# Transposing q beside k in fp32, splitting at the eviction, and assembling the score operands with on-chip transfers

### Which function is being tuned?

```python
# q, k, v: [4, 8, 576, 64] float32, f: [4, 8, 576]
def _attn_ref(q, k, v, f):
    scores = scale * np.matmul(q, k.transpose(0, 1, 3, 2))
    cum = np.cumsum(np.log(np.clip(f, 0.0001, 1.0)), axis=-1)
    decay = cum[:, :, :, None] - cum[:, :, None, :]
    scores = np.where(causal, -1000000000.0, scores + decay)
    scores = scores - np.max(scores, axis=-1, keepdims=True)
    attn = np.exp(scores)
    attn = attn / (np.sum(attn, axis=-1, keepdims=True) + 1e-09)
    return np.matmul(attn, v).astype(np.float32)

# x: attention output as [2304, 512]
_moe_ref:  (1 / (1 + exp(-(x @ w_gate))) * (x @ w_val)) @ w_out     # hidden 1536
_moe2_ref: elu(x @ w_in) @ w_out                                     # hidden 2048
```

### What does the change do?

q and k are loaded side by side, so that one fp32 transpose of a 128 x 128 tile gives q's columns in rows 0 to 63 and k's in rows 64 to 127: five transposes per head. ScalarE writes the rounded part of the result out of PSUM, and VectorE the rest. Four transfers from SBUF to SBUF, each of 64 rows of 2,304 bytes, then put the operands together: first q's hi and lo into a tile of their own, and, once those have landed, k's lo and hi into the rows where q stood. All of that is done two heads ahead instead of one, with four operand buffers instead of two. GpSimd no longer touches q and k.

```diff
-    EARLY = 7
+    EARLY = 6
...
+            def q_side(h, r):
+
+                sp.wait_ge(s_qkhi, 2 * h + 2)
+                sp.wait_ge(s_qklo, 2 * h + 2)
+                for a in range(2):
+                    sp.dma_start(qkt[a * D:(a + 1) * D, r, 2, :].bitcast(F32), qkt[0:D, r, a, :].bitcast(F32)
+                                 ).then_inc(s_qside, 16)
+
+            def k_side(h, r):
+
+                sp.wait_ge(s_qside, 32 * h + 32)
+                for a in range(2):
+                    sp.dma_start(qkt[0:D, r, a, :].bitcast(F32), qkt[D:P, r, 1 - a, :].bitcast(F32)
+                                 ).then_inc(s_kside[r % 2], 16)
...
             load_decay(0, 0)
             load_decay(1, 1)
             load_pair(1, 1, range(3))
+            for h in range(2):
+                q_side(h, h)
+                k_side(h, h)
 
             def step(s, c, i):
+                if within(s, 0, NH - 3):
+                    q_side(s + 2, (c + 2) % 4)
                 if within(s, 0, NH - 3):
                     sp.wait_ge(s_max, 5 * s + 5)
                     load_decay(s + 2, c % 2)
+                    k_side(s + 2, (c + 2) % 4)
...
-                hi(q2[:, hh, :, 0:D], raw[:, slot, 0, hh]).then_inc(s_qkhi, 1)
-                hi(k2[:, hh, :, 0:D], raw[:, slot, 1, hh]).then_inc(s_qkhi, 1)
-                hi(k2[:, hh, :, 2 * D:3 * D], raw[:, slot, 1, hh]).then_inc(s_qkhi, 1)
...
-            def qt_copy(h, r, m):
-
-                act.wait_ge(s_qt, 4 * h + m + 1)
-                if m < 3:
-                    nc.scalar.copy(qkt[:, r, m, 0:FULL * P], q_bank(m)).then_inc(s_qta, 1)
...
+            def qk_hi(h, r, m):
+
+                act.wait_ge(s_qt, 2 * h + m + 1)
+                cols = (slice(0, FULL * P), slice(FULL * P, S))[m]
+                nc.scalar.copy(qkt[:, r, 0, cols], q_bank(m)[:, 0:(FULL * P, REST)[m]]).then_inc(s_qkhi, 1)
...
+            def qk_lo(h, r, m):
+
+                dve.wait_ge(s_qkhi, 2 * h + m + 1)
+                cols = (slice(0, FULL * P), slice(FULL * P, S))[m]
+                cut_lo(qkt[:, r, 1, cols], q_bank(m)[:, 0:(FULL * P, REST)[m]], qkt[:, r, 0, cols]
+                       ).then_inc(s_qklo, 1)
...
-                if m < 3:
-                    for t in range(FULL):
-                        last = nc.tensor.transpose(dst[:, t * P:(t + 1) * P], src[m][:, t], ident_r[:, :])
+                if m == 0:
+                    for t in range(FULL):
+                        last = nc.tensor.transpose(dst[:, t * P:(t + 1) * P],
+                                                   raw_qk[:, slot, hh, t].rearrange("p a d -> p (a d)"),
+                                                   ident[:, :])
...
-                    pe.wait_ge(s_qta, 3 * s + 3)
-                    pe.wait_ge(s_qtd, s + 1)
+                    done = at_hand(pe, 32 * ((s - c % 2) // 2) + 32)
+                    pe.wait_ge(s_cast, 3)
+                    pe.wait_ge(s_kside[c % 2], done)
```

More of the change, by code:

```diff
@@ L103, in fused_kernel @@
         spare = sb("spare", [P, 1], F32)
-        with nc.sbuf_tensor("raw", [P, 2, 3, 2, QT, D], F32) as raw:
+        with nc.sbuf_tensor("raw", [P, 2 * 3 * 2 * QT * D], F32) as raw:
             pass
@@ L110, in fused_kernel @@
         xpart = [x[:, 0:NK * T].rearrange("p (k t) -> p k t", k=NK) for x in
-                 (raw[:, :, :, :, :, :].rearrange("p r a h t d -> p (r a h t d)"), late)]
+                 (raw, late)]
         at = (EARLY + 1) * 2 * UNIT1
@@ L125, in fused_kernel @@
         pt_b = [pt[:, a, KA * QA:].rearrange("p (k q) -> p k q", k=KB) for a in range(2)]
-        qkt = carve(2 * 3 * S).rearrange("p (r a s) -> p r a s", r=2, a=3)
+        qkt = carve(4 * 3 * S).rearrange("p (r a s) -> p r a s", r=4, a=3)
         v2 = carve(4 * QT * P).rearrange("p (r t n) -> p r t n", r=4, t=QT)
-        q2 = acts[:, 0:2 * QT * P].rearrange("p (r t n) -> p r t n", r=2, t=QT)
-        k2 = carve(2 * QT * 3 * D).rearrange("p (r t n) -> p r t n", r=2, t=QT)
+        raw_qk = raw[:, 0:8 * QT * D].rearrange("p (r h t a d) -> p r h t a d", r=2, h=2, t=QT, a=2)
+        raw_v = raw[:, 8 * QT * D:].rearrange("p (r h t d) -> p r h t d", r=2, h=2, t=QT)
         pflat = probs[:, :, :].rearrange("p a n -> p (a n)")
@@ L160, in p_bank @@
         def p_bank(t):
-            return ps[:, T_BANK + (0, 2, 0, 1, 2)[t], :]
+            return ps[:, T_BANK + (2, 1, 0, 1, 2)[t], :]
         def q_bank(m):
-            return ps[:, T_BANK + (0, 1, 2, 1)[m], :]
+            return ps[:, T_BANK + m, :]
         def pt_blocks(a, t):
@@ L193, in fused_kernel @@
         s_decay = [sem(f"s_decay{i}") for i in range(2)]
-        s_qkhi = sem("s_qkhi")
-        s_qlo = sem("s_qlo")
-        s_klo = sem("s_klo")
         s_vhi = sem("s_vhi")
@@ L199, in fused_kernel @@
         s_qt = sem("s_qt")
-        s_qta = sem("s_qta")
-        s_qtd = sem("s_qtd")
+        s_qkhi = sem("s_qkhi")
+        s_qklo = sem("s_qklo")
+        s_qside = sem("s_qside")
+        s_kside = [sem(f"s_kside{i}") for i in range(2)]
         s_score = sem("s_score")
@@ L325, in load_full @@
                 one = (q_d, k_d, v_d)[a][bass.ds(2 * n + hh, 1), :, :].rearrange("h s d -> (h s) d")
-                sp.dma_start(raw[:, slot, a, hh, 0:FULL, :],
-                             one[0:FULL * P, :].rearrange("(t p) d -> p t d", p=P)).then_inc(loaded, 16)
+                dst = raw_qk[:, slot, hh, 0:FULL, a, :] if a < 2 else raw_v[:, slot, hh, 0:FULL, :]
+                sp.dma_start(dst, one[0:FULL * P, :].rearrange("(t p) d -> p t d", p=P)).then_inc(loaded, 16)
             def load_rest(a, n, slot, loaded):
-                sp.dma_start(raw[0:REST, slot, a, :, FULL, :],
-                             (q_d, k_d, v_d)[a][bass.ds(2 * n, 2), FULL * P:S, :].rearrange("h p d -> p h d")
+                dst = raw_qk[0:REST, slot, :, FULL, a, :] if a < 2 else raw_v[0:REST, slot, :, FULL, :]
+                sp.dma_start(dst, (q_d, k_d, v_d)[a][bass.ds(2 * n, 2), FULL * P:S, :].rearrange("h p d -> p h d")
                              ).then_inc(loaded, 16)
+            def q_side(h, r):
[9 more added lines that the diff above has]
+                                 ).then_inc(s_kside[r % 2], 16)
             def load_pair(n, slot, arrays):
@@ L413, in step @@
                 if isinstance(s, int) and s == 0:
-                    sp.wait_ge(s_klo, 2)
+                    sp.wait_ge(s_qt, 4)
                     sp.wait_ge(s_vlo, 2)
@@ L419, in step @@
                     n = half_of(s, c, i, 1)
-                    sp.wait_ge(s_klo, s + 3)
+                    sp.wait_ge(s_qt, 2 * s + 6)
                     load_pair(n + 2, (c + 1) // 2 % 2, (0, 1))
@@ L430, in step @@
                     sp.wait_ge(s_vlo, NH - 2)
-                    sp.wait_ge(s_klo, NH - 2)
+                    sp.wait_ge(s_qt, 2 * NH - 4)
                     load_x_part(0, 1)
@@ L547, in cut_vhi @@
                     pool.wait_ge(s_pv, used)
-                hi(v2[:, c % 4, :, 0:D], raw[:, slot, 2, hh]).then_inc(s_vhi, 1)
+                hi(v2[:, c % 4, :, 0:D], raw_v[:, slot, hh]).then_inc(s_vhi, 1)
             def cut_vlo(h, n, c):
                 pool.wait_ge(s_vhi, h + 1)
-                lo(v2[:, c % 4, :, D:2 * D], raw[:, c // 2 % 2, 2, c % 2], v2[:, c % 4, :, 0:D]
+                lo(v2[:, c % 4, :, D:2 * D], raw_v[:, c // 2 % 2, c % 2], v2[:, c % 4, :, 0:D]
                    ).then_inc(s_vlo, 1)
@@ L558, in _ @@
             pool.wait_ge(s_zero, 1)
-            for part in (cut_qk, cut_vhi, cut_vlo):
+            for part in (cut_vhi, cut_vlo):
                 part(0, 0, 0)
@@ L592, in scale @@
                                             ).then_inc(s_prob, 1)
-                cut(cut_qk)
                 scale(0)
@@ L652, in output @@
                 nc.scalar.copy(xo[:, c % 2, g * QA:g * QA + n], ps[:, O_BANK + g, 0:n]).then_inc(s_o, 1)
-            for m in (0, 1, 3):
-                qt_copy(0, 0, m)
+            for h in range(2):
+                for m in range(2):
+                    qk_hi(h, h, m)
             def step(s, c, i):
@@ L662, in operand @@
                 def operand(m):
-                    if within(s, 0, NH - 2):
-                        qt_copy(s + 1, (c + 1) % 2, m)
+                    if within(s, 0, NH - 3):
+                        qk_hi(s + 2, (c + 2) % 4, m)
                     elif s == NH - 1:
-                        for kk in {0: (0,), 1: (1,), 3: (2, 3)}[m]:
-                            cut_x(0, 0, kk, [(s_qt, 4 * NH)])
+                        for kk in {0: (0, 1), 1: (2, 3)}[m]:
+                            cut_x(0, 0, kk, [])
                 def exp(t):
@@ L685, in step @@
                 exp(2)
-                operand(3)
                 turn(1)
@@ L717, in gated_unit @@
                 if X_CUT <= j < X_CUT + NK:
-                    used = [(s_klo, NH), (s_vlo, NH)] if first(t) else [(s_val, U1 * t)]
+                    used = [(s_qt, 2 * NH), (s_vlo, NH)] if first(t) else [(s_val, U1 * t)]
```

(91 more changed lines are left out.)

### What did one profiled run look like?

How to read it: one execution, slowest core, us unless ns; L and a number is a source line. 1 busy time by engine, 2 the same in 40 slices (tenths; PEclk the granted TensorE clock), 3 DMA queues, 4 the chain that set the end, 5 groups by cost and what they waited for, 6 DMA issues and landing times.

```text
span 1115.9 us, 18776 instructions
## 1 busy us (share of the span) xinstructions
PE 1099.6 (99%) x6560; PEld 1029.4 (92%) x6560; DVE 541.4 (49%) x1312; ACT 428.3 (38%) x1087; POOL 215.9 (19%) x361
## 2 busy tenths in 40 slices
PE   6999999999999999999999999999999999999998
PEld 5888888889999999999999999999999999999997
DVE  7888888896852212122122256553433334343333
ACT  5999999983212212112122121232323223232222
POOL 6677777784001001001010000000000000000000
PEclk9999999999999999999999999999999999999999
DMA  6455555566432002020020034300101010010000
GB/s 157 123 142 135 130 138 136 140 178 188 127 95 85 1 10 76 1 87 1 1 85 1 1 113 132 115 19 1 57 1 57 1 41 16 0 56 0 29 1 29
DMA packets 107741, 75.46 MB, mean 68 GB/s; under 512 B 60768, under 2 KB 93536, under 8 KB 107680
## 3 DMA queue, kind: packets, MB, share of 16 engines
q1 hardware_dynamic: 107680, 74.62, 23.6%
HBM read 55.65 MB, written 18.95 MB: 67 GB/s over the span
## 4 chain that ended last, share of the span: by engine, by line
PE 97%; DVE 1%; SPq 1%; issue 1%; ACT 0%; DMA 0%; POOL 0%; DVEq 0%
PE ps L1133 20%; PE ps L1135 19%; PE ps L1134 19%; PE ps L1205 18%; PE ps L1060 6%; PE ps L1044 5%; PE ps L998 3%; PE ps L1019 2%; PE ps L1020 2%; PE ps L1001 1%; PE ps L1021 1%; PE ps L1027 1%; PE ps L1028 1%; SPq L326 0%; PE ps L1029 0%
## 5 line engine op out<-in xcount | busy, mean ns | idle before, releaser
L1205 PE MATMUL ps<-weights,hid 128*128 128x512 f32 x864 | 213.5, 391 | 0.7 <-DVE hid L767 0.7
L1205 PEld LDWEIGHTS ps<-weights,hid 128*128 128x128 f32 x864 | 160.7, 188 | 28.9 <-DVE hid L767 1.1
L1133 PE MATMUL ps<-acts_odd,weights 128*128 128x384 f32 x480 | 161.6, 337 | 0.8 <-issue 0.8
L1134 PE MATMUL ps<-acts_odd,weights 128*128 128x384 f32 x480 | 161.5, 336 | 0.0
L1133 PE MATMUL ps<-acts,weights 128*128 128x384 f32 x480 | 161.0, 335 | 0.4 <-DVE acts L767 0.4
L1135 PE MATMUL ps<-acts_odd,weights 128*128 128x384 f32 x480 | 161.4, 336 | 0.0
L1135 PE MATMUL ps<-acts,weights 128*128 128x384 f32 x480 | 161.0, 335 | 0.0
L1134 PE MATMUL ps<-acts,weights 128*128 128x384 f32 x480 | 160.7, 335 | 0.0
L916 DVE TENSOR_TENSOR probs<-ps,probs 128x384 f32<-128x384 f32 x72 | 40.1, 557 | 245.4 <-PE ps L1135 245.4
L767 DVE TENSOR_TENSOR hid<-probs,hid 128x384 fp32r<-128x384 f32 x168 | 94.1, 560 | 97.5 <-ACT hid L727 55.7
L933 DVE TENSOR_SCALAR probs<-probs 128x384 f32<-128x384 f32 x96 | 34.5, 360 | 179.6 <-ACT probs L725 179.6
(11 more groups left out here) (88 smaller groups left out, 1864.7 us busy)
## 6 DMA issues: line engine op xcount, KB each, us to landing
late<-cum_scratch SPq DMA_DIRECT2D x32, 288.0 KB, 3.4
x_scratch<-late SPq DMA_DIRECT2D x64, 144.0 KB, 2.4
stage<-in_moe_w_out_dram SPq DMA_DIRECT2D x28, 256.0 KB, 3.4
xraw<-x_scratch SPq DMA_DIRECT2D x6, 768.0 KB, 5.4
y_scratch<-probs SPq DMA_DIRECT2D x6, 768.0 KB, 4.2
xraw<-y_scratch SPq DMA_DIRECT2D x6, 768.0 KB, 5.5
raw<-in_q_dram SPq DMA_DIRECT2D x32, 128.0 KB, 2.4
raw<-in_k_dram SPq DMA_DIRECT2D x32, 128.0 KB, 2.5
```

What stands on the lines that cost most here:

```text
L1133: nc.tensor.matmul(o, w(0), x(0), start=start, stop=False)
L1134: nc.tensor.matmul(o, w(0), x(1), start=False, stop=False)
L1205: last = nc.tensor.matmul(o, hid[:, r, a, m * P:(m + 1) * P], weights[:, at:at + DM], start=u == 0 and a + w_lo == 0, stop=u == U2 - 1 and ...
```

### How fast was the old version?

| what | value |
|---|---|
| median of the runs | 1117.82 us |
| span of the profiled execution (the lowest run was 1116.06 us) | 1115.9 us |
| TensorE busy, share of the span | 99% |
| VectorE, ScalarE, GpSimd busy, share of the span | 49%, 38%, 19% |
| VectorE, ScalarE, GpSimd busy in 60 to 100 us (attention) | 35.22, 36.70, 29.28 us of 40 |
| DMA share and rate in the same 40 us | 0.57, 137 GB/s |
| one head in attention (transposes of q and k begin at 103.17 and 110.74) | 7.57 us |

### Faster or slower?

Change in run time: +5.1%.

The changed kernel takes 1174.6 us (1172.87 to 1175.89, four runs), against 1118.2 us before: a ratio of 1.0506, 95% interval 1.0491 to 1.0522. It is slower by 56 us. One of the four runs before the change took 1198.64 us, in a slower state, and is left out of the ratio. The profiled execution's span is 1173.0 us.

The account below looks back on a forecast made before the run. The prediction took the in-order sync queue to bound attention after the change, at 8.5 us per head instead of TensorE's 7.57. Sum: 1118 + 22 (queue) + 10 - 3 (start) - 3 (last heads) = 1144 us, range 1108 to 1166.

Parts of the forecast that it names:

- The mechanism: Attention: the in-order sync queue takes over from TensorE as the limit, 8.5 us per head against today's 7.57.
- three terms of the sum: Added to 1118 us: 22 for heads 4 to 28, 10 less 3 for the start, less 3 for the last heads.
- The term for the queue: Heads 4 to 28: 17.0 us of sync queue for two heads, 24 x 0.93 = about 22 us lost.
- the start: Before head 4: first scores 10 us late behind the second pair's loads, 3 us of it regained.
- The last heads: Last four heads, after which no more loads are issued: a win of 0.8 us each, 3 us together.
- TensorE's gain: Attention: fifteen transposes (1.4 us) replaced by five fp32 ones (0.6 us), 0.8 us less TensorE per head, 25 us over 32.

### Why was the prediction right about the cause and wrong about the size?

The forecast was 1144 us (1108 to 1166), slower with a chance of 0.55. The kernel is slower, but 1174.6 us lies outside the range. The mechanism was the one forecast; three terms of the sum were wrong in size, one of them in sign too.

**The cause was named rightly.** The prediction said that the sync queue, which issues every DMA in order, might take over from TensorE. In attention the change makes the in-order sync queue the limit. Before, a head took 7.56 us and TensorE set it. After, the queue needs 18.39 us for two heads, 9.2 per head, and a head takes 9.15 us. Two kernels show it from both sides. With the loads of q, k and v left out from the third pair on, and every on-chip transfer kept, a head took 6.99 us and the kernel 1113.7 us. With each k transfer issued in two halves, the same bytes, a head took 10.55 us and the kernel 1217.2 us. DMA bandwidth is not it: with an eighth of the transferred bytes and as many issues, the DMA share was back at 0.55 and the kernel still took 1154.0 us.

**The term for the queue was too small; this is the main step that failed.** The prediction put it at 10.8 us for the old work of two heads, 3.6 for eight new issues and 2.6 for two waits, together 17.0. The eight issues took 1.18, 1.11, 1.14 and 1.10 us in pairs, 4.5 in all: 0.57 each, like the stores, where a value between the decay load (0.35) and the store (0.57) had been taken. The waits, less the decay load inside, took 1.5 us each, 3.0 in all. The rest of the 18.39 us is again 10.8. Both new terms could have been had from the rows of before: the stores already showed 0.57, and a landing of 2.4 us less an issue of 0.57 and a decay load of 0.35 is 1.48 us and not the 1.3 that the prediction wrote. With these the sum is 18.3. From head 4 to head 28 the loss is 38.1 us instead of 22; this one term is 16 of the 30.6 us missed.

**In the start, what was won back was lost again.** The prediction had the first scores 10 us late, because the first transfers stand behind the second pair's loads, and won 3 us of that back before head 4, "while the queue is not yet the limit". The first scores began at 21.60 instead of 10.27 (TensorE waited 12.36 us for the transfers), 11.3 us late, so the 10 holds. By head 2 the lag had shrunk to 8.6 us. But at head 3 it was 13.1 and at head 4 13.2 us: the third pair's loads held back head 3's q transfers until 36.23. What failed is where the limit by the queue was thought to set in: at head 3 and not at head 4. With all loads from the third pair on left out, head 4's fourth score tile (its 128x512 one) came at 50.45 instead of 43.51, 6.9 us late, which is the 7 of the prediction. This step missed by 6 us.

**The last heads did not win.** The prediction gave the last four heads 3 us; from head 28 to head 31 6.9 us were lost (28.7 against 21.7). With no more q, k and v to load, the queue has issues to spare, but the transfers queue behind two loads of 768 KB and the first weights of the gated layer. The slowest q transfer landed 6.9 us after issue, against 2.4 as a rule. With those loads issued after the last transfers, the slowest q transfer landed after 4.1 us and the three heads took 24.4 us, but the kernel still 1175.2 us, as VectorE and the next layer then waited for that input. This step missed by 10 us and had the wrong sign. The three misses add up to 32 us, of which about 1 us came back behind head 31.

**TensorE's gain was real but smaller.** The prediction had five transposes in place of fifteen save 0.8 us per head. With the transfers left out a head took 6.99 us, 0.58 less than before, and the kernel 1103.2 us. The fifteen old ones took 1.40 us, as forecast; the five new ones took 0.75 us (118.06 to 118.81 in the timeline), not 0.6. In the changed kernel none of the 0.58 us is visible, since TensorE waits for the queue.

**Reordering recovers part.** The queue stands still because it must not overwrite k's destination before q has been read from there. With the k transfers issued behind the stores instead, the wait is filled with other issues: 1158.0 us. A head then takes 8.59 us, not the 7.95 worked out from the queue alone, because the queue in turn waited 10.0 us (in 200), 8.2 of them for outputs that it was to store. That is 0.43 us per head; the issues alone came to 8.1.

The Trainium skill, page "DMA: Bandwidth & Descriptors", section "Two DMAs through the same engine are not ordered", has the issuing engine wait on the first DMA's semaphore before it issues the dependent one; the profile shows what that costs in an in-order queue, 25.2 us of waits between 60 and 260 us. The same page's section "Issuing engines are not separate DMA queues" calls the time to initiate a DMA usually small relative to the DMA itself. For one transfer the trace agrees, 0.57 against 2.4 us; but two heads need 15 issues before the change (nine loads, two decay loads, four stores) and 23 after it, and after the change their sum, with the two waits, set the pace.

### What carries over to other kernels?

Add up the queue that issues the DMAs like any other engine: its issues, and every wait that it passes in order, per unit of work, against what that unit takes now. A profile shows it as a queue timeline without long gaps, even while the DMA engines are only 73% busy. Replacing 0.58 us of TensorE work per head by four issues of 0.57 us and a 1.5 us wait is a loss as soon as that queue has less room than this. Do the sum with the row of the nearest shape and not with a middle value. Put dependent transfers far enough apart that their wait is filled, and check what loads stand ahead of them, at the start and at the end too. Whether the transfers would have cost less on the queue of a second engine was not measured.

### What did the runs show of the hardware?

A transfer of 64 rows within SBUF took about as long to issue as a store to HBM of the same size (1.10 to 1.18 us for two, against 1.19 to 1.24) and as long to land (2.4 us). Halving its rows to 32 did not make the issue cheaper: four took 2.46 us, 0.62 each. With an eighth of the bytes the q transfers landed 1.8 us after issue instead of 2.4 (medians), the time from the q issue to the k issue fell by 0.7 us, and the issue took as long as before (1.17 us for two).

TensorE's granted clock was the lower, the more TensorE waited for on-chip transfers. Between 60 and 260 us it was 1.00 without the transfers, 0.96 with 14.9 us of such waits (an eighth of the bytes), 0.89 with 22.4 us (the changed kernel) and 0.84 with 38.5 us (the k transfers in halves). In the changed kernel, after a wait of 3.58 us, the granted clock was 0.50 from 126.58 to 131.90, the level of 1.2 GHz, and the first score matmul took 0.58 us; a head later, from 136.09 to 139.12, it was 1.00, the level of 2.4 GHz, and the same matmul took 0.36 us:

```profile
126.58 0.58 PE L1013 MATMUL ps<-weights 128*128 128x256 f32 x1 [3.58 <-DMA weights<-weights]
...
136.09 0.36 PE L1013 MATMUL ps<-weights 128*128 128x256 f32 x1
```

The stretch to the fourth score tile took 5.32 us against 3.03 us. In the changed kernel the queue waited only 0.2 us in 200 for an output, so the lower clock can hardly have cost it anything there. With the k transfers issued later the queue waited 8.2 us for outputs, which a lower clock (0.90) delays. How much of the 8.59 us per head of that kernel is due to it was not separated.
